# Experts' first products by a seven-product scheme, and second products mixed into the next step, in an attention + experts + MLP kernel

## What was changed

The experts' first products now go in 32 steps: 16 quarters of 256 hidden features, each on two sides of 768 tokens (384 of either batch). In a step the 2 x 2 blocks of weights and of x are combined beforehand so that 7 block products (6 matmuls of 384 columns each) give what 8 did. The sums of weight blocks are made on GpSimd, the sums of x blocks in the attention stage on VectorE, and the sums of products on VectorE, before the gating. The block products take three PSUM banks, the second products the other five. The 8 second products of a step (6 matmuls of 384 columns each) stand between the block products of the next step. The MLP goes in 8 quarters of 256 hidden features with chunks of 512 tokens; its second products stand between its first ones, four hidden tiles behind. There GpSimd no longer makes the low parts (VectorE does), and all the squares are on ScalarE.

```diff
+P1, P6, P5, P2, P7, P4, P3 = range(7)
+PRODUCTS = ((0, 0, 0, True), (4, 4, 1, True), (3, 3, 2, True), (1, 1, 0, False), (5, 5, 1, False),
+            (2, 6, 1, False), (6, 2, 2, False))
+FOLLOW = ((0,), (1,), (2,), (3,), (4, 5), (6,), (7,))
+DOWN = KT * BATCH
+DOWN_BANK, DOWN_BANKS = 3, 5
+R_RING = 6
...
+            def w_sums(q):
+                a11, a12 = w_raw[:, 0, 0:FF2], w_raw[:, 0, FF2:512]
+                a21, a22 = w_raw[:, 1, 0:FF2], w_raw[:, 1, FF2:512]
+                pool.wait_ge(s_raw[0], 16 * (q + 1))
+                pool.wait_ge(s_raw[1], 16 * (q + 1))
+                if q >= 1:
+                    pool.wait_ge(s_wlo, w1_count(q - 1))
+                pool.tensor_tensor(w_sum[:, 0, :], a21, a22, ALU.add).then_inc(s_wsum, 1)
+                pool.tensor_tensor(w_sum[:, 2, :], a11, a21, ALU.subtract).then_inc(s_wsum, 1)
+                pool.wait_ge(s_wsum, 4 * q + 1)
+                pool.tensor_tensor(w_sum[:, 1, :], w_sum[:, 0, :], a11, ALU.subtract).then_inc(s_wsum, 1)
+                pool.wait_ge(s_wsum, 4 * q + 3)
+                pool.tensor_tensor(w_sum[:, 3, :], a12, w_sum[:, 1, :], ALU.subtract).then_inc(s_wsum, 1)
...
+            def h_low(s, i):
+                f, b = RESULTS[i]
+                n = 4 * s + i
+                at = slice(CT * b, CT * (b + 1))
+                pool.wait_ge(s_hhi, n + 1)
+                pool.tensor_tensor(hs_lo[:, s % 2, f, at], r_ring[:, n % R_RING, :],
+                                   f32(hs_hi[:, s % 2, f, at]), ALU.subtract).then_inc(s_hlo, 1)
...
+            for v in range(GATES):
+                q = QUARTERS + v // (2 * CHUNKS)
+                act.wait_ge(s_g, v + 1)
+                if v >= T_RING:
+                    act.wait_ge(s_r2, v - T_RING + 1)
+                act.activation(kf[:, v % T_RING, :], ps[:, v % GATE_BANKS, :], ACT.Copy, scale=INV_2PI).then_inc(s_k, 1)
+                if v >= 1:
+                    gate_high(v - 1)
+                act.wait_ge(s_r2, v + 1)
+                if v >= T_RING:
+                    act.wait_ge(s_gate, v - T_RING + 1)
+                act.activation(cs[:, v % T_RING, :], rr[:, v % T_RING, :], ACT.Sin, scale=0.5).then_inc(s_sin, 1)
+                act.wait_ge(s_sin, v + 1)
+                act.activation(cs[:, v % T_RING, :], cs[:, v % T_RING, :], ACT.Square, scale=SQRT_2).then_inc(s_sq, 1)
+                if q + 1 < ALL_QUARTERS:
+                    if v % 6 in (1, 2):
+                        w1_piece(q + 1, v % 6 - 1)
+                    if v % 6 in (4, 5):
+                        w2_piece(q + 1, v % 6 - 4)
+            gate_high(GATES - 1)
...
+            def x_parts(p):
+                side, at = x_columns(2 * p)
+                b0, b1 = bank_of(2 * p), bank_of(2 * p + 1)
+                t1, t2, t3, t4 = (tsum[:, p % 2, 2 * i:2 * i + 2, :] for i in range(4))
...
+                dve.tensor_copy(t3, b1[:, 0:2, :]).then_inc(s_b12, 1)
+                dve.wait_ge(s_b12, p + 1)
+                dve.tensor_tensor(t1, t3, b0[:, 0:2, :], ALU.subtract).then_inc(s_tsum, 1)
+                dve.tensor_tensor(t3, b1[:, 2:4, :], t3, ALU.subtract).then_inc(s_tsum, 1)
+                dve.wait_ge(s_tsum, 4 * p + 1)
+                dve.tensor_tensor(t2, b1[:, 2:4, :], t1, ALU.subtract).then_inc(s_tsum, 1)
+                dve.tensor_tensor(xs_lo[:, side, 0:4, at], b0, f32(xs_hi[:, side, 0:4, at]),
+                                  ALU.subtract).then_inc(s_xlo, 1)
+                dve.wait_ge(s_tsum, 4 * p + 3)
+                dve.tensor_tensor(t4, b0[:, 2:4, :], t2, ALU.subtract).then_inc(s_tsum, 1)
+                dve.tensor_tensor(xs_lo[:, side, 4:6, at], b1[:, 2:4, :], f32(xs_hi[:, side, 4:6, at]),
+                                  ALU.subtract).then_inc(s_xlo, 1)
...
+            def sum_of(s, i, bank, other):
+                if 4 * s + i >= R_RING:
+                    dve.wait_ge(s_hlo, 4 * s + i - R_RING + 1)
+                dve.tensor_tensor(ring(s, i), bank, other, ALU.add).then_inc(s_t, 1)
+            def weighted(s, i, source):
+                e = s // (4 * SIDES)
+                f, b = RESULTS[i]
+                dve.scalar_tensor_tensor(out=ring(s, i), in0=source, scalar=0.0, in1=prob(e)[:, y_columns(s % SIDES, b)],
+                                         op0=ALU.max, op1=ALU.mult).then_inc(s_r, 1)
...
+            for s in range(STEPS):
+                q, side = s // SIDES, s % SIDES
+                if s % (4 * SIDES) == 0:
+                    dve.wait_ge(s_p[s // (4 * SIDES)], 16)
+                down(s - 1, 0)
+                dve.wait_ge(s_prod1, s + 1)
+                dve.wait_ge(s_prod, 7 * s + P6 + 1)
+                dve.tensor_tensor(u2, bank_b, prod1, ALU.add).then_inc(s_u, 1)
+                down(s - 1, 1)
+                if side == 0:
+                    w1_piece(q + 1, 0)
+                else:
...
+                    w2_piece(q + 1, 0)
+                down(s - 1, 2)
+                dve.wait_ge(s_prod, 7 * s + P2 + 1)
+                if 4 * s >= R_RING:
+                    dve.wait_ge(s_hlo, 4 * s - R_RING + 1)
+                weighted(s, 0, bank_a)
+                down(s - 1, 3)
+                dve.wait_ge(s_prod, 7 * s + P7 + 1)
+                dve.tensor_tensor(u3, bank_b, prod1, ALU.add).then_inc(s_u, 1)
+                dve.wait_ge(s_u, 2 * s + 2)
+                sum_of(s, 1, bank_c, u3)
+                down(s - 1, 4)
+                dve.wait_ge(s_t, 3 * s + 1)
+                weighted(s, 1, ring(s, 1))
+                if side == 0:
+                    w1_piece(q + 1, 1)
+                else:
+                    w2_piece(q + 1, 1)
+                down(s - 1, 5)
+                dve.wait_ge(s_prod, 7 * s + P4 + 1)
+                sum_of(s, 2, bank_b, prod1)
+                down(s - 1, 6)
+                dve.wait_ge(s_t, 3 * s + 2)
+                weighted(s, 2, ring(s, 2))
+                if side == 0 and q + 1 < QUARTERS:
+                    w1_piece(q + 1, 2)
+                dve.wait_ge(s_prod, 7 * s + P3 + 1)
+                sum_of(s, 3, bank_c, u2)
+                down(s - 1, 7)
+                dve.wait_ge(s_t, 3 * s + 3)
+                weighted(s, 3, ring(s, 3))
+            for i in range(DOWN):
+                down(STEPS - 1, i)
...
+            def gate_low(v):
+                dve.wait_ge(s_ghi, v + 1)
+                at = (slice(None), v // 2 % CHUNKS, v % 2, slice(None))
+                dve.tensor_tensor(h2_lo[at], gg[:, v % T_RING, :], f32(h2_hi[at]), ALU.subtract).then_inc(s_glo, 1)
...
+            for v in range(GATES):
+                q = QUARTERS + v // (2 * CHUNKS)
+                t = v % T_RING
+                bank = ps[:, v % GATE_BANKS, :]
+                dve.wait_ge(s_k, v + 1)
+                if v >= T_RING:
+                    dve.wait_ge(s_sin, v - T_RING + 1)
+                dve.scalar_tensor_tensor(out=rr[:, t, :], in0=kf[:, t, :], scalar=-C1, in1=bank, op0=ALU.mult,
+                                         op1=ALU.add).then_inc(s_r1, 1)
+                down2(2 * (v - LAG))
+                dve.wait_ge(s_r1, v + 1)
+                dve.scalar_tensor_tensor(out=rr[:, t, :], in0=kf[:, t, :], scalar=-C2, in1=rr[:, t, :],
+                                         op0=ALU.mult, op1=ALU.add).then_inc(s_r2, 1)
+                if v >= 1:
+                    gate_low(v - 1)
+                down2(2 * (v - LAG) + 1)
+                if q + 1 < ALL_QUARTERS:
+                    if v % 6 in (2, 3):
+                        w1_piece(q + 1, v % 6 - 2)
+                    if v % 6 == 5:
+                        w2_piece(q + 1, 0)
+                if v % 6 == 0 and QUARTERS < q:
+                    w2_piece(q, 1)
+                dve.wait_ge(s_sq, v + 1)
+                dve.scalar_tensor_tensor(out=gg[:, t, :], in0=cs[:, t, :], scalar=1.0, in1=bank, op0=ALU.subtract,
+                                         op1=ALU.mult).then_inc(s_gate, 1)
+            gate_low(GATES - 1)
+            for i in range(2 * (GATES - LAG), 2 * GATES):
+                down2(i)
...
+            def product(s, i):
+                w, x, bank, opens = PRODUCTS[i]
+                q, side = s // SIDES, s % SIDES
+                for k in range(2):
+                    of = slice(FF2 * w + P * k, FF2 * w + P * (k + 1))
+                    for n, (ww, xx) in enumerate(((w1_hi, xs_hi), (w1_hi, xs_lo), (w1_lo, xs_hi))):
+                        mm = pe.matmul(ps[:, bank, 0:CT], ww[:, q % 2, of], xx[:, side, 2 * x + k, :],
+                                       start=(opens and k == 0 and n == 0), stop=(k == 1 and n == 2),
+                                       skip_group_check=True)
+                mm.then_inc(s_prod, 1)
...
+            def down(s, i):
+                if s < 0:
+                    return
+                b, d = i // KT, i % KT
+                g = DOWN * s + i
+                if i == 0 and s % SIDES == 0:
+                    pe.wait_ge(s_wlo, w2_count(s // SIDES, 1))
+                if d == 0:
```

(193 more changed lines are left out.)

468 lines of the change are left out of this document (246 added, 222 removed).

## The program it belongs to

```python
# attention: batch 2, 8 heads, 768 tokens, head size 64, decayed linear attention in blocks
x = attn_out.transpose(0, 2, 1, 3).reshape(1536, 512)
# experts: 4 of them, D = 512, F = 1024
p = domain_probs / (domain_probs.sum(-1, keepdims=True) + 1e-09)
for e in range(4):
    h = np.maximum(x @ w1[e], 0.0)
    out += p[:, e:e + 1] * (h @ w2[e])
# MLP: d_ff = 2048
h = out @ w_in
g = h * np.cos(h)
return g @ w_out
```

## The kernel as it stood

| | before |
|---|---|
| time, median of 3 runs | 884.99 us (884.92 to 886.6) |
| profiled execution: its own time, and its span | 886.95 us, 885.2 us |
| PE busy (matmul) | 841.1 us, 95% |
| PEld busy (weight loads) | 697.6 us, 79% |
| DVE busy | 429.9 us, 49% |
| ACT busy | 244.3 us, 28% |
| POOL busy | 235.7 us, 27% |
| chain that ended last, by engine | PE 83%, DVE 7%, issue 6%, ACT 2%, DMA 1% |

### Profiler output for the unedited kernel

One profiled execution on the slowest core, in us unless ns is written; L12 is line 12 of the kernel. 1 busy time (PEld: TensorE's weight loads), 2 busy tenths in 40 slices (PEclk: granted clock), 3 DMA queues, 4 the chain that ended last, 5 costly groups with the idle time before them and its releaser, 6 DMA issues.

```text
span 885.2 us, 10096 instructions
## 1 busy us (share of the span) xinstructions
PE 841.1 (95%) x4100; PEld 697.6 (79%) x4100; DVE 429.9 (49%) x558; ACT 244.3 (28%) x466; POOL 235.7 (27%) x181
## 2 busy tenths in 40 slices
PE   7999999999999999999999999995999699699978
PEld 6888888888888888888888888884888488488766
DVE  6665325325335335335334334369339627934942
ACT  4723013013013013013013023266017306602710
POOL 3634014024024024024024025434104302500520
PEclk8999999999999999999999999998999899899979
DMA  9952101102102101102002002001101100100012
GB/s 318 327 191 60 36 1 60 36 1 61 36 0 60 37 3 62 31 13 60 24 12 60 24 15 57 24 13 47 36 1 49 26 22 24 36 13 1 0 49 95
DMA packets 19858, 44.74 MB, mean 51 GB/s; under 512 B 2344, under 2 KB 2392, under 8 KB 19812
## 3 DMA queue, kind: packets, MB, share of 16 engines
q1 hardware_dynamic: 19812, 44.10, 15.9%
HBM read 40.93 MB, written 3.17 MB: 50 GB/s over the span
## 4 chain that ended last, share of the span: by engine, by line
PE 83%; DVE 7%; issue 6%; ACT 2%; DMA 1%; SPq 0%; DVEq 0%; ACTq 0%
PE ps L637 45%; PE ps L622 36%; DVE yp L511 2%; DVE yp L524 2%; DVE w_lo L439 2%; DMA yp<-att_in 1%; ACT kdec L329 1%; DVE yp L530 1%; PE ps L585 1%; PE ps L550 0%; PE ps L560 0%; DVE yp L410 0%; DVE yp L515 0%; DVE x_lo L432 0%; ACT yp L365 0%
## 5 line engine op out<-in xcount | busy, mean ns | idle before, releaser
L637 PE MATMUL ps<-h_hi,w_hi 128*128 128x512 f32 x576 | 228.5, 397 | 33.2 <-issue 33.2
L637 PE MATMUL ps<-h_lo,w_hi 128*128 128x512 f32 x576 | 227.5, 395 | 0.0
L637 PE MATMUL ps<-h_hi,w_lo 128*128 128x512 f32 x576 | 227.2, 394 | 0.0
L622 PE MATMUL ps<-x_hi,w_hi 128*128 128x512 f32 x576 | 224.2, 389 | 0.0
L622 PE MATMUL ps<-x_hi,w_lo 128*128 128x512 f32 x576 | 224.1, 389 | 0.0
L622 PE MATMUL ps<-x_lo,w_hi 128*128 128x512 f32 x576 | 224.1, 389 | 0.0
L291 POOL TENSOR_TENSOR h_lo<-r_ring,h_hi 128x512 fp32r<-128x512 f32 x96 | 123.7, 1292 | 376.3 <-ACT h_hi L348 376.3
L348 ACT ACTIVATE h_hi<-r_ring 128x512 fp32r<-128x512 f32 x96 | 60.7, 632 | 397.5 <-DVE r_ring L495 397.5
L485 DVE TENSOR_TENSOR yp<-ps,yp 128x512 f32<-128x512 f32 x108 | 74.6, 691 | 185.8 <-PE ps L637 185.8
L637 PEld LDWEIGHTS ps<-h_hi,w_hi 128*128 128x128 f32 x576 | 110.4, 192 | 57.9 <-issue 34.7
L439 DVE TENSOR_TENSOR w_lo<-w_raw,w_hi 128x512 fp32r<-128x512 f32 x96 | 105.8, 1102 | 64.7 <-ACT w_hi L310 64.7
(11 more groups left out here) (45 smaller groups left out, 366.6 us busy)
## 6 DMA issues: line engine op xcount, KB each, us to landing
w_raw<-w_in SPq DMA_DIRECT2D x96, 256.0 KB, 2.6
yp<-att_in SPq DMA_DIRECT2D x24, 512.0 KB, 6.7
yp<-p_scr SPq DMA_DIRECT2D x4, 768.0 KB, 6.5
out<-yp SPq DMA_DIRECT2D x12, 256.0 KB, 2.0
dps<-dp_in SPq DMA_DIRECT2D x1, 24.0 KB
p_scr<-dps SPq DMA_DIRECT2D x1, 24.0 KB
lam<-lam_in SPq DMA_DIRECT2D x1, 6.0 KB, 1.7
```

Of the source, the lines that this page charges most:

```text
L622: mm = pe.matmul(ps[:, g % BANKS, :], w[:, f, at], x[:, k, chunk(c)], start=(k == 0 and n == 0), stop=(k == KT - 1 and n == 2))
L637: mm = pe.matmul(ps[:, g % BANKS, :], w[:, s, at], x[:, f, chunk(c)], start=(f == 0 and n == 0), stop=(f == HF - 1 and n == 2))
```

## A guess before measuring

TensorE was taken to bound the kernel. From 885 us, experts -24, stalls +13, MLP -30 and attention +2 gave 846, taken as 844 us, range 822 to 872.

## Timing with the edit

New time over old: 0.9859, so faster.

The changed kernel took 873.57 us (median of 4 runs, 872.91 to 873.9) beside 885.8 us for the kernel before (884.92 to 887.46): ratio 0.9859, interval 0.9841 to 0.9877. It is 1.4% faster. 844 us was forecast, and the range began at 822 and ended at 872. The profiled execution took 872.91 us, its span is 871.1 us.

What follows compares the result with a forecast made beforehand.

Steps and rivals of the forecast that it cites:

- The attention stage: Attention: x sums on VectorE add about 2 us per block pair; 6 us show, less 4 us: net 2 us more.
- an earlier start: Attention's end: the experts' first side can start with half of x, which takes 4 us off.
- The experts' matmuls: Experts: 2880 matmuls of 384 columns at 172 ns take 496 us, not 520 us: 24 us less.
- 13 us of stalls: Experts: VectorE's program order ties TensorE's banks to it, charged at 0.4 us a step, 13 us.
- the weight split: Experts, VectorE: splits at 1194 ns per 512 columns, with 17 passes, make about 12 us a step.
- The strongest way to slower: Experts: a 188 ns weight load floors each matmul; experts take 590 us, kernel about 905 us; slower has chance 0.08.
- The MLP: MLP: four hidden tiles of lag remove most idle time and some slow clock; net 30 us less.

## Looking back

### Why the prediction was wrong

The direction was right, the size was not: forecast was 41 us less, measured 12.2 us less (885.8 to 873.57 us), and the time lies above the range. The main cause of the small gain is a new wait in the attention stage. That stage grew by 28.7 us (the experts' first product begins at 83.7 us instead of 55.0) and gave back most of the 42.8 us that the experts (5.3) and the MLP (37.5) gained.

- **The attention stage was charged 2 us: this step failed.** The prediction counted VectorE's added passes (2 us for each of six block pairs) and let 6 us of them show, less 4 us for an earlier start; it did not follow the recurrence through the engines' programs, and it had no term for splitting the sums, 1.06 us on ScalarE and 2.36 us on GpSimd for each pair. The added passes themselves were sized right, five of 0.42 us a pair; what they hold up was not. VectorE's state update waited 17.1 us for GpSimd's decay of the state, where it had waited 2.4 us before. The sums of x blocks on VectorE, their high parts on ScalarE and their low parts on GpSimd stand, in program order, ahead of the state's decay and of the next masks, and they hold the PSUM banks of the next pair. With the x sums left out altogether, and nothing else of the change (the products then read plain x blocks), the first product began at 54.6 us and the kernel took 844.14 us, 29.4 us less than the changed kernel. With only GpSimd's low parts put behind the state decay, it took 862.99 us: 10.6 us are that order. With the sums made but not split it took 853.28 us: VectorE's sums alone cost 9.1 us. The 9.7 us between 862.99 and 853.28 us are what the splitting costs even in the later order. No run divided them further, but the traces show the weight splits that VectorE makes ahead of the masks held up: 11.8 us instead of 2.4 us passed there over three pairs, and TensorE waited 11.0 us for masks instead of 1.1 us. With the sums behind the next masks, on top of GpSimd's later low parts, nothing was gained (866.02 us, 860.03 to 867.05 us, beside 862.99 us); TensorE then waited 18.2 us for the banks.
- **Idle time also cost clock.** In the first 55 us of the changed kernel TensorE was busy for 36.4 us and the granted clock was 0.81; with the x sums left out it was busy for 46.6 us and the clock was 0.97 (means over stretches at 2.4 and at 1.2 GHz). In the changed kernel the clock was still 0.77 from 75 to 90 us and 0.66 from 90 to 100 us. So the 29.4 us hold slower matmuls as well as waits. That share was not isolated.
- **The experts' matmuls: the term was mis-sized, in both parts.** Expected were 172 ns a matmul and 24 us less, then 13 us of stalls back. Measured were 176.6 ns (the mean from start to start between 150 and 500 us) against 226.7 ns for 512 columns (522.4 us / 2304): 2880 matmuls come to 508.6 us instead of 522.4, 14 us less. Stalls inside the steps did not come: TensorE was busy 99.9 us in 100. Instead 8.5 us (517.1 less 508.6) went mostly at the two ends of the stage, in waits and in the slow clock of its first 16 us. VectorE took about 10.4 us a step (65.7% of 15.9 us), not 12; most of the difference is the weight split, which took 683 ns and not 1194 ns. Why it was shorter there was not tested. The net, 5.3 us less, is near half of the 11 us forecast.
- **The strongest way to slower, a weight load as a floor of 188 ns under a matmul, did not come.** Matmuls went every 176.6 ns with weight loads recorded at 188 ns, and with 256 columns every 120 ns. Its 905 us did not follow from the prediction's own terms either: with 590 us instead of 520 us for the experts, 30 us less for the MLP and 2 us more for attention, 885 us become 927 us.
- **The cost beside the columns.** 120 ns for 256 columns and 226.7 ns for 512 both leave 13 ns above the columns at 2.4 GHz. For 384 columns that gives 173 ns. The mean of 176.6 ns in the experts' stage and of 230.6 ns in the MLP (512 columns, 620 to 840 us) are 3 to 4 ns more; in both places first and second products alternate, and the cause was not tested. The Trainium skill, "TensorE: Matmul & The Clock Gate", section "Back-to-back issue gap", states N/2.4 + 2.5 ns for the isolated gap at the warm clock. By that formula an estimate for 384 columns is 162.5 ns; the trace does not agree and decides, 176.6 ns.
- **The MLP: right in kind, and larger.** Forecast was 30 us less, measured 37.5 us. With the second products mixed into the first ones four tiles behind, TensorE's idle time ahead of second products went from 33.2 to 1.2 us, and the granted clock was 1.00 from 600 to 850 us where it had been 0.74 and 0.91 in places. The trace shows this; no run made the mixing alone, and the change also moved the low parts from GpSimd to VectorE and all the squares to ScalarE.

### What to carry to other kernels

When a change adds work to an engine in a stage with a recurrence (here each pair of blocks needs the attention state of the one before), don't price it by busy time alone: write down what stands ahead of each step of the recurrence in every engine's program, and which PSUM bank the new work holds. Here work that would fill some 2 us of VectorE a pair cost 29.4 us of the kernel, over a third of it by the place of one GpSimd instruction. Filling a latency with independent matmuls from other tiles (the MLP here) can pay twice, in idle time and in the granted clock: both changed together in the MLP's trace.

### What the runs showed of the hardware beside that

A weight split with both operands in SBUF took 683 ns for 512 columns in the experts' stage after the change and 1194 ns before it. In the attention stage of the changed kernel one took 2437 ns, beginning 0.5 us after a GpSimd pass over 1024 columns; the timeline, where the two splits (512 and 256 columns) are one line:

```profile
49.74 2.37 POOL L319 TENSOR_TENSOR x_lo<-att,x_hi 128x1024 fp32r<-128x1024 f32 x1 [5.17 <-ACT x_hi L435]
50.22 3.84 DVE L594 TENSOR_TENSOR w_lo<-w_raw,w_hi 128x512 fp32r<-128x512 f32 x2 [1.31 <-ACT w_hi L399]
```

The masks (L547), with one operand in PSUM, kept 1.21 us beside GpSimd passes (one from 35.10 us, beside a pass of 2.37 us from 34.89 us). GpSimd's pass ended at 52.11 us and the first split at 52.66 us (50.22 + 2.44), 0.55 us later, so it did most of its work behind the pass. With GpSimd's low parts of the x sums left out, three later 512-column splits took 681 to 683 ns. These splits are not off the path: the next masks began at 53.98 us behind them, and TensorE's products from those masks waited 2.57 us, until 55.25 us. The Trainium skill, "SBUF — State Buffer", section "🔬 SBUF: two separate sides", says that a VectorE instruction with two SBUF inputs and a GpSimd instruction that reads SBUF exclude each other for a whole instruction. By that rule, the trace agrees: 2437 ns beside 683 ns. In the MLP, where GpSimd has nothing to do after the change, VectorE's second reduction step fell from 893 to 681 ns.
